# Group 3's scatters, its ranks, and the buffers of the first routed blocks

### What is the reference?

```python
def _moe_ref(x, domain_probs, w1, w2):          # 4 experts, F = 1024
    p = domain_probs / (domain_probs.sum(-1, keepdims=True) + 1e-09)
    for e in range(E):
        h = np.maximum(x @ w1[e], 0.0)
        out += p[:, e:e + 1] * (h @ w2[e])
...
def _moe2_ref(x, w_gate, w_noise, noise, w1, w2):   # 8 experts, F = 1024
    logits = x @ w_gate
    noise_scale = np.log1p(np.exp(x @ w_noise))
    noisy_logits = logits + noise_scale * noise
    top2 = np.argpartition(-noisy_logits, 2, axis=1)[:, :2]
    ...
    for e in range(E):
        for k in range(2):
            mask = top2[:, k] == e
            h = np.maximum(x[mask] @ w1[e], 0.0)
            out[mask] += top2_w[mask, k, None] * (h @ w2[e])
```

### What was edited?

It touches the seam between domain and routed experts:

- GpSimd, expert 1's first piece: the scatter of group 3 now stands between the rounding and the subtraction; before, it stood ahead of the second piece's rounding. The third piece waits for block 0's output in place of block 1's first hidden half.
- TensorE: group 3's transposes and logits stand one pass later in block 0; group 3's ranks stand between the two halves of block 1's first product, not behind it; block 0's output passes, block 1's h transposes, block 1's output passes and block 2's x transposes are interleaved.
- Block 0's h is split into buffers of its own, and block 1's output goes to a PSUM bank of its own.
- ScalarE takes these in a matching order: softplus of group 3 ahead of block 0's second relu, block 1's h ahead of block 0's output, block 2's x ahead of block 1's output.

```diff
--- before.py
+++ after.py
@@ -823,6 +823,7 @@
         sh = tail("h", [P, F])
         shh, shl = (tail(f"h{c}", [P, FK, P], F32R) for c in "hl")
         sy = tail("y", [P, DM])
+        s0hh, s0hl = (m.at(f"sl_first_h{c}", [P, FK, P], F32R, m.x + 22528 + 4096 * n) for n, c in enumerate("hl"))
         w1v = w1b.rearrange("e (g c p) f -> (e g) p c f", p=P, g=2)
         w2v = w2b.rearrange("e (g c p) d -> (e g) p c d", p=P, g=2)
 
@@ -1054,17 +1055,17 @@
                         pool.wait_ge(multiplied, TG * KC)
                     else:
                         pool.wait_ge(raw_next[piece % 2], d * 32 + (16 * (piece // 2) - 32 + 16 * (piece % 2)))
-                    if isinstance(d, int) and d == 1 and piece == 1:
-                        pool.wait_ge(place_ready, 3)
-                        scatter(3)
                     if isinstance(d, int) and d == 1 and piece == 2:
-                        pool.wait_ge(sh_ready, 2)
+                        pool.wait_ge(sy_ready, 1)
                     pool.wait_ge(e_split, d * 8 + 2 * piece)
                     rounded(pool, one, high[:, at], raw[piece % 2][:]).then_inc(e_split, 1)
                     if piece < 3:
                         load_piece(d, piece + 1)
                     elif not last:
                         load_piece(d + 1, 0)
+                    if isinstance(d, int) and d == 1 and piece == 0:
+                        pool.wait_ge(place_ready, 3)
+                        scatter(3)
                     pool.wait_ge(e_split, d * 8 + (2 * piece + 1))
                     pool.tensor_tensor(low[:, at], raw[piece % 2][:], f(high[:, at]), ALU.subtract).then_inc(e_split, 1)
 
@@ -1271,12 +1272,9 @@
 
             def expert_hidden(n):
 
-                if isinstance(n, int) and n < 2:
-                    par = 0
-                else:
-                    e = pe.value_load(table[0:1, 0, bass.ds(n, 1)], min_val=0, max_val=E2 - 1)
-                    par = pe.value_load(table[0:1, 1, bass.ds(n, 1)], min_val=0, max_val=1)
-                    pe.wait_ge(e_split, e * 8 + 4)
+                e = pe.value_load(table[0:1, 0, bass.ds(n, 1)], min_val=0, max_val=E2 - 1)
+                par = pe.value_load(table[0:1, 1, bass.ds(n, 1)], min_val=0, max_val=1)
+                pe.wait_ge(e_split, e * 8 + 4)
                 pe.wait_ge(x_lo, n + 1)
                 pe.wait_ge(sh_taken, n * 2)
                 for half in range(2):
@@ -1304,49 +1302,61 @@
                         mm = pe.transpose(ps_t[:, half, c * P:(c + 1) * P], sh[:, at:at + P], ident[:])
                     mm.then_inc(sh_turned, 1)
 
+            def out_pass(n, k, par):
+                high, low = (s0hh, s0hl) if isinstance(n, int) and n == 0 else (shh, shl)
+                to = psQ[0] if isinstance(n, int) and n == 1 else ps_y
+                a, w = ((high, e2h), (high, e2l), (low, e2h))[k]
+                for c in range(FK):
+                    mm = pe.matmul(to[:], a[:, c, :], weight_at(w, par, c // 4 * 4096 + c % 4 * DM),
+                                   start=k + c == 0, stop=k == 2 and c == FK - 1)
+                if k == 2:
+                    mm.then_inc(sy_ready, 1)
+
             def expert_out(n):
 
-                if isinstance(n, int) and n < 2:
-                    par = 0
-                    pe.wait_ge(first_w2_lo, 2)
-                else:
-                    e = pe.value_load(table[0:1, 0, bass.ds(n, 1)], min_val=0, max_val=E2 - 1)
-                    par = pe.value_load(table[0:1, 1, bass.ds(n, 1)], min_val=0, max_val=1)
-                    pe.wait_ge(e_split, e * 8 + 8)
+                e = pe.value_load(table[0:1, 0, bass.ds(n, 1)], min_val=0, max_val=E2 - 1)
+                par = pe.value_load(table[0:1, 1, bass.ds(n, 1)], min_val=0, max_val=1)
+                pe.wait_ge(e_split, e * 8 + 8)
                 pe.wait_ge(sh_lo, n * 2 + 2)
-                if not isinstance(n, int) or n >= 1:
-                    pe.wait_ge(sy_taken, n + 1)
-                for k, (a, w) in enumerate(((shh, e2h), (shh, e2l), (shl, e2h))):
-                    for c in range(FK):
-                        mm = pe.matmul(ps_y[:], a[:, c, :], weight_at(w, par, c // 4 * 4096 + c % 4 * DM),
-                                       start=k + c == 0, stop=k == 2 and c == FK - 1)
-                mm.then_inc(sy_ready, 1)
+                pe.wait_ge(sy_taken, n + 1)
+                for k in range(3):
+                    out_pass(n, k, par)
 
             over_experts(pe, body, last)
 
             pe.wait_ge(e_split, 4)
             pe.wait_ge(x_lo, 1)
             hidden_pass(0, 0, 0, 0)
+            hidden_pass(0, 0, 1, 0)
             for c in range(KC):
                 turn(3, c)
-            hidden_pass(0, 0, 1, 0)
-            logits(3, 0)
-            logits(3, 1)
             hidden_pass(0, 0, 2, 0)
-            logits(3, 2)
-            logits(3, 3)
+            for c in range(KC):
+                logits(3, c)
             hidden_pass(0, 1, 0, 0)
             turn_back(3)
             hidden_pass(0, 1, 1, 0)
             hidden_pass(0, 1, 2, 0)
             turn_h(0)
             turn_x(1)
-            expert_hidden(1)
+            pe.wait_ge(x_lo, 2)
+            pe.wait_ge(sh_taken, 2)
+            for k in range(3):
+                hidden_pass(1, 0, k, 0)
             rank(2)
-            expert_out(0)
+            for k in range(3):
+                hidden_pass(1, 1, k, 0)
+            pe.wait_ge(first_w2_lo, 2)
+            pe.wait_ge(sh_lo, 2)
+            out_pass(0, 0, 0)
+            out_pass(0, 1, 0)
             turn_h(1)
-            expert_out(1)
+            out_pass(0, 2, 0)
+            pe.wait_ge(sh_lo, 4)
+            out_pass(1, 0, 0)
+            out_pass(1, 1, 0)
             turn_x(2)
+            out_pass(1, 2, 0)
             pe.wait_ge(tables_ready, 1)
             expert_hidden(2)
             turn_x(3)
@@ -1389,6 +1399,7 @@
                 act.activation(lgT[:], psQ[g % 2][0:4 * E2, 0:HALF], ACT.Copy).then_inc(taken, 1)
 
             def softplus(b):
+
                 t0, n = BATCHES[b]
                 act.wait_ge(magnitude_ready, b + 1)
                 act.activation(t[1][:, 0:n, :], t[0][:, 0:n, :], ACT.Exp, scale=-1.0).then_inc(exp_ready, 1)
@@ -1447,14 +1458,16 @@
             def slot_h_high(n):
                 for half in range(2):
                     act.wait_ge(sh_turned, n * 2 + (half + 1))
-                    act.activation(shh[:, half * 4:(half + 1) * 4, :].rearrange("p c t -> p (c t)"), ps_t[:, half, :],
+                    to = s0hh if isinstance(n, int) and n == 0 else shh
+                    act.activation(to[:, half * 4:(half + 1) * 4, :].rearrange("p c t -> p (c t)"), ps_t[:, half, :],
                                    ACT.Copy).then_inc(sh_hi, 1)
 
             def take_y(n):
                 act.wait_ge(sy_ready, n + 1)
                 if not isinstance(n, int) or n >= 1:
                     act.wait_ge(y_written, n * 16)
-                act.activation(sy[:], ps_y[:], ACT.Copy).then_inc(sy_taken, 1)
+                src = psQ[0] if isinstance(n, int) and n == 1 else ps_y
+                act.activation(sy[:], src[:], ACT.Copy).then_inc(sy_taken, 1)
                 act.wait_ge(sy_taken, n + 2)
                 act.dma_start(ys[bass.ds(n * P, P), :], sy[:]).then_inc(y_written, 16)
 
@@ -1464,16 +1477,16 @@
                 x_high(3, c)
             relu_half(0, 0)
             take_logits(3)
+            softplus(2)
             relu_half(0, 1)
-            softplus(2)
             slot_x_high(1)
             slot_h_high(0)
             take_ratio(2)
             relu(1)
+            slot_h_high(1)
             take_y(0)
-            slot_h_high(1)
+            slot_x_high(2)
             take_y(1)
-            slot_x_high(2)
             act.wait_ge(tables_ready, 1)
             relu(2)
             slot_x_high(3)
@@ -1743,11 +1756,12 @@
                                   f(high[:].rearrange("p c t -> p (c t)")), ALU.subtract).then_inc(x_lo, 1)
 
             def slot_h_low(n):
+                high, to = (s0hh, s0hl) if isinstance(n, int) and n == 0 else (shh, shl)
                 for half in range(2):
                     dve.wait_ge(sh_hi, n * 2 + (half + 1))
                     at = (slice(None), slice(half * 4, (half + 1) * 4), slice(None))
-                    dve.tensor_tensor(shl[at].rearrange("p c t -> p (c t)"), ps_t[:, half, :],
-                                      f(shh[at].rearrange("p c t -> p (c t)")), ALU.subtract).then_inc(sh_lo, 1)
+                    dve.tensor_tensor(to[at].rearrange("p c t -> p (c t)"), ps_t[:, half, :],
+                                      f(high[at].rearrange("p c t -> p (c t)")), ALU.subtract).then_inc(sh_lo, 1)
 
             slot_x_low(0)
             gather(E - 1, G_ALL - 1, TG - 1, 0, PAST[-1])
```

### What does the profiler show before the change?

One profiled execution on the slowest core, in us unless ns is written; L12 is line 12 of the kernel. 1 busy time (PEld: TensorE's weight loads), 2 busy tenths in 40 slices (PEclk: granted clock), 3 DMA queues, 4 the chain that ended last, 5 costly groups with the idle time before them and its releaser, 6 DMA issues.

```text
span 1256.3 us, 19748 instructions
## 1 busy us (share of the span) xinstructions
PE 1180.2 (94%) x6254; PEld 1038.7 (83%) x6255; DVE 535.7 (43%) x1153; ACT 419.5 (33%) x855; POOL 585.7 (47%) x294
## 2 busy tenths in 40 slices
PE   5999999996999999999999999997899999999991
PEld 4888888985999999999999998985678888888871
DVE  5999999995222222222222223446341111111112
ACT  2888888884111111111111112222122222222222
POOL 4255454445542222213040405035785996996713
PEclk9999999998999999999999999998899999999996
DMA  4333333230963131221000101023443443443426
GB/s 121 75 94 80 80 90 92 68 108 20 392 234 148 47 110 65 89 116 56 11 33 33 34 34 68 1 109 126 156 137 109 143 153 134 146 144 131 129 91 209
DMA packets 49643, 132.42 MB, mean 105 GB/s; under 512 B 6720, under 2 KB 12864, under 8 KB 46528
## 3 DMA queue, kind: packets, MB, share of 16 engines
q1 hardware_dynamic: 34384, 83.62, 21.0%
q0 software_dynamic: 11184, 40.90, 9.6%
q10 hardware_dynamic: 4032, 7.34, 1.6%
HBM read 73.77 MB, written 44.30 MB: 94 GB/s over the span
## 4 chain that ended last, share of the span: by engine, by line
PE 70%; DVE 2%; POOL 1%; ACT 1%; DMA 1%; issue 1%; ACTq 0%; POOLq 0%; DVEq 0%
PE m_psH L1101 21%; PE m_psY L1118 21%; PE sl_psH L1267 12%; PE sl_psY L1321 12%; PE sl_psT L1304 2%; PE sl_psX L1294 1%; POOL m_raw L1088 1%; PE rt_psQ L1154 0%; DMA m_rest<-sorted_y,rt_level 0%; DVE rt_level L1677 0%; DVE rt_u L1579 0%; PE rt_psX L1142 0%; DVE rt_levelf L1674 0%; DVE sl_hl L1749 0%; POOL m_rest L1088 0%
## 5 line engine op out<-in xcount | busy, mean ns | idle before, releaser
L1369 ACT ACTIVATE m_hh<-m_psH 128x384 fp32r<-128x384 f32 x128 | 63.0, 492 | 442.7 <-PE m_psH L1101 442.7
L1101 PE MATMUL m_psH<-x,m_w1h 128*128 128x384 f32 x1024 | 200.8, 337 | 4.4 <-PEq L131 4.4
L1101 PEld LDWEIGHTS m_psH<-x,m_w1h 128*128 128x128 f32 x1024 | 180.9, 189 | 7.1 <-issue 4.7
L1510 DVE SCALAR_TENSOR_TENSOR m_hl<-m_psH,m_hh 128x384 fp32r<-128x384 f32 x128 | 71.4, 558 | 203.7 <-ACT m_hh L1369 203.7
L1521 DVE SCALAR_TENSOR_TENSOR acc<-m_psY,m_gates,acc 128x512 f32<-128x512 f32 x84 | 63.0, 750 | 146.6 <-PE m_psY L1118 145.6
L91 POOL TENSOR_TENSOR m_w1h<-m_w1raw,one 128x2048 fp32r<-128x2048 f32 x8 | 28.8, 3601 | 190.1 <-PE m_psH L1101 176.7
L1101 PE MATMUL m_psH<-x,m_w1l 128*128 128x384 f32 x512 | 110.0, 336 | 0.0
L1118 PE MATMUL m_psY<-m_w2h,m_hh 128*128 128x512 f32 x384 | 103.9, 392 | 0.0
L1118 PE MATMUL m_psY<-m_w2l,m_hh 128*128 128x512 f32 x384 | 103.3, 391 | 0.0
L1118 PE MATMUL m_psY<-m_w2h,m_hl 128*128 128x512 f32 x384 | 102.9, 390 | 0.0
L370 POOL TENSOR_TENSOR acc<-olow,rnorm 64x384 f32 (+1 forms) x32 | 32.3, 1008 | 144.5 <-DVE olow L677 144.5
(11 more groups left out here) (243 smaller groups left out, 2218.6 us busy)
## 6 DMA issues: line engine op xcount, KB each, us to landing
m_raw<-in_moe_w POOLq DMA_DIRECT2D x27, 1024.0 KB, 5.8
sorted_x<-zero SPq DMA_DIRECT2D x6, 4096.0 KB, 16.9
m_w1raw<-in_moe_w SPq DMA_DIRECT2D x8, 1024.0 KB, 5.0
m_w2raw<-in_moe_w SPq DMA_DIRECT2D x8, 1024.0 KB, 6.4
sl_xrow<-sorted_x SPq DMA_DIRECT2D x28, 256.0 KB, 2.7
sorted_y<-sl_y ACTq DMA_DIRECT2D x28, 256.0 KB, 2.0
k<-kN SPq DMA_DIRECT2D x32, 192.0 KB
m_raw<-in_moe_w SPq DMA_DIRECT2D x5, 1024.0 KB, 5.1
```

Source lines behind the costliest of these rows:

```text
L1101: mm = pe.matmul(psH[fc % 2][:, 0:HALF], w[u][:, c, fc * P:(fc + 1) * P], x[:, b * KC + c, cols], start=n + c == 0, stop=n == 2 and c == K ...
L1369: act.activation(hh[g % 2][:, fc, :], psH[fc % 2][:, 0:HALF], ACT.Relu).then_inc(h_hi, 1)
L1510: dve.scalar_tensor_tensor(hl[g % 2][:, fc, :], psH[fc % 2][:, 0:HALF], 0.0, f(hh[g % 2][:, fc, :]), ALU.max, ALU.subtract).then_inc(h_lo, 1)
```

### How long did it take before?

| what | value |
|---|---|
| time, median of 3 runs | 1257.29 us (1256.64 to 1258.45) |
| profiled execution: time, span | 1257.86 us, 1256.3 us |
| PE, DVE, ACT, POOL busy | 94%, 43%, 33%, 47% of the span |
| share of PE in the chain that ended last | 70%, of it the first and second routed products 12% each |
| granted PE clock, 850 to 862, 862 to 875, 875 to 890, 890 to 905, 905 to 920 us | 1.00, 0.81, 0.93, 0.77, 1.00 |
| 24 matmuls of one product of a block, in the chain: block 1 first, block 1 second, block 2 first | 7.68, 7.30, 7.34 us |
| the same in the blocks from 936 us on | 5.49 or 5.50 us |
| PE busy in 940 to 980, 980 to 1020, 1060 to 1100, 1100 to 1200 us | all of each |

### What happened to the run time?

The edit cost 0.58% of the run time.

The changed kernel is slower. Seven executions took 1260.36 to 1268.87 us, median 1264.56, against 1256.64 us for the kernel before: ratio 1.0058, 95% interval 1.0036 to 1.0081. Timed a second time it took 1262.1 to 1267.97 us, median 1266.25, against 1255.27: ratio 1.0086, interval 1.0061 to 1.0110: 0.6 and 0.9%, both clear of the noise. The forecast was 1244.5 us.

The account below looks back on a forecast made before the run. TensorE was taken to bound the kernel; block 2 starting 11 us earlier plus some 2 us from its clock made about 13 us off 1257.3, forecast 1244.5 us, range 1239 to 1251.

Parts of the forecast that it names:

- the first wait: TensorE's 7.24 us idle before block 1, put down to GpSimd's subtraction; block 1 should start about 5 us earlier.
- the next waits: TensorE's idle 2.25 us before block 1's second product and 2.17 us before block 2, most of it to be removed.
- the 887 forecast: Block 2's x transposes were to come near 887 us, held by its rows, and its first matmul near 889.
- near 872.5: Group 3's scatters, at 883.09 us before, were to come at about 872.5 us.
- 13 had been forecast: Block 2's first matmul 11 us earlier, plus some 2 us from a higher clock in block 2.
- some 20 us: Total loss at the seam between domain and routed experts, TensorE's gaps and low clock together.
- nothing is given back: After the seam no gain is lost, since GpSimd finishes expert 1's weights earlier too.
- a shift of the first blocks moving the end one for one: After the seam TensorE runs block after block without a gap, so earlier first routed blocks end the kernel equally earlier.
- The rival I named: Group 3's places come no earlier, the 4.51 us subtraction delays expert 1's weights: about 1261 us; slower given 0.05.
- the 13 argued: Whole gain forecast for the kernel: about 13 us off 1257.3 us.

### Why was the prediction wrong?

**The main cause: a chain of small VectorE operations that nothing near it needs was stalled behind GpSimd and held block 4.** The chain is the row ordering: 17 operations that work out where each token's two result rows lie, needed only by the gather at the end of the kernel, but standing between block 3's splits and block 4's x in VectorE's program. The change brought it 11.5 us forward with the first routed blocks (898.73 in place of 910.21 us), but GpSimd's splitting of the second half of expert 1's weights only 2.6 us (899.09 in place of 901.68), so more of that splitting stood beside it. It needs 3.9 us when GpSimd stands still, and lasted 19 to 31 us in four traces (12.45 us before), and TensorE stood idle 7.9 to 19.6 us ahead of block 4 (1.01 us before). Cut into six parts behind later blocks' splits, it left a kernel of 1246.4 us (ratio to the kernel before 0.9925, 0.9906 to 0.9945), against 1264.6 and 1266.3 us in the two timings of the changed one; the same cut of the kernel before changed nothing (ratio 0.9995, 0.9985 to 1.0006). With the row ordering at its old place and GpSimd held until it was done, it took 3.9 us and the kernel 1252.3 us, though the weights now came later. The first of these changes shows that the row ordering holds block 4, the last that GpSimd's splitting is what stalls it.

**Right: the first wait was GpSimd's subtraction.** I had said that a VectorE operation of 4.99 us, ending just with GpSimd's subtraction, was behind the 7.24 us wait ahead of block 1, and that putting the scatters first would bring block 1 about 5 us forward. The operation took 0.39 us and block 1 came 5.4 us earlier, counted from block 0 (13.96 in place of 19.39 us).

**Right in kind, a little too large: the next waits.** I had expected block 2 about 11 us earlier, held by its rows, and some 2 us more from its clock. It came 9.1 us earlier counted from block 0 (37.40 in place of 46.48), with 1.55 us of wait for the rows. Its transposes came at 887.79 us, close to the 887 forecast, but partly by luck: the scatters began at 874.64 us and not near 872.5, and the load of the rows took 2.6 us and not 4.0. Block 1's first half still ran at a low clock, ahead of the ranks that the scatters wait for: in the chain its 12 matmuls took 5.49 us, which 24 take later. The clock from 875 to 905 us was full, as expected, block 2's first product took 5.48 us in place of 7.34, and block 3 came 10.9 us earlier, where 13 had been forecast. (The gaps and the slow matmuls that I had put at some 20 us add up to 17.5 by their own rows; the sum did not use it.)

**Wrong: "nothing is given back", a shift of the first blocks moving the end one for one.** That step held only if each later wait moved with the blocks. It put what block 4 would wait at nothing more than before, and there 6.9 us or more of the 11 gained by block 3 were lost: counted from block 0, block 4 began 0.1 to 4.0 us earlier than before in three traced executions and 7.8 us later in the fourth. The row ordering had been close to the path already: before the change it was 12.45 us long, two of its operations were stalled, for 3.49 and 5.10 us, and it ended 1 us too late for TensorE. I had seen the same kind of stall and priced it at the seam alone. Brought forward, the chain lost the quiet place that its tail had: GpSimd had waited 2.41 us there for block 2's output, and that output now came early enough (done at 910.11 in place of 921.70 us), so GpSimd went on to the next expert's weights after 0.29 us. In the four traces each gap of 0.15 to 1.9 us let one or more small operations through, and the next one waited to the end of an instruction of 3.6 or 4.6 us.

**Then the clock.** Behind the gap TensorE ran low again: in the execution of 1260.36 us the granted clock was 0.80 and 0.81 from 905 to 920 and from 920 to 940 us (1.00 in both before), four matmuls took 2.07 us and then 1.07, that is 1.2 GHz and then 2.4, and block 4's first product took 7.96 us in the chain where 5.5 is usual. From block 4's start to the end the four traced executions took 1.6 to 3.6 us longer than the kernel before. In the execution of 1264.71 us, block 3's output came 9.5 us later than before, counted from block 0; block 0 itself began 2.6 us earlier, and the difference, 6.9, is the 6.8 us by which the span is longer (1263.1 and 1256.3).

**The rival I named did not happen.** It was that group 3's places come no earlier, so that GpSimd's subtraction, now behind the scatters, delays expert 1's weights. The places came 7.9 us earlier (874.19 in place of 882.12), the scatters 8.5 us, and expert 1's weights were done at 917.66 us (913.16 + 4.50) in place of 920.27. Without the row ordering in the way the change is worth about 10 us and not the 13 argued: 1246.4 us, against 1256.3 us for the kernel before, timed with it.

The Trainium skill, page "SBUF — State Buffer", section "Who interferes with whom", says that VectorE and GpSimd share one pair of ports, that the one that issues first gets it for its whole instruction and the other blocks fully, that copies, casts and tensor-scalar operations can contend for it, that operations with two inputs in SBUF do so with a GpSimd instruction that reads SBUF, and that on Trainium2 reductions (tensor_reduce) never do. On which operations are stalled the traces agree: TENSOR_SCALAR, CAST and TENSOR_TENSOR from SBUF were stalled to the end of GpSimd's instruction; a TENSOR_REDUCE at 899.31 us ran in 0.35 us within one that lasted from 899.09 to 902.74, and the subtraction that makes x's low half, with one of its inputs in PSUM, took 0.68 or 0.69 us throughout the seam. That the first one keeps the ports they do not bear out: by the recorded starts the CAST of 5.15 us began at 903.02 us, 0.50 us before the GpSimd subtraction that it ended with, and it was the CAST that was stalled. GpSimd was issuing a transfer at that moment; whether that has to do with it, no run here shows.

What stays open: the changed kernel's executions took 1253.97 to 1268.87 us, 13 in all. Which stalls an execution meets varied, and in the four that were traced block 4 follows the row ordering; but block 0's start varied too, from 849.48 to 852.87 us, and only one of the four (1264.71 us) lies near the medians, so how much of the spread is the row ordering's is not shown. The two shortest executions were taken on one occasion, on another chip than the second timing, and the kernel before took 1254.39 us there: on that occasion little or nothing was lost. What shifts the gaps between GpSimd's instructions from one execution to the next (their waits for weights varied) was not tried.

### What carries over to other kernels?

Before bringing a stretch forward, list what each engine has in its program just ahead of the next thing that the bottleneck needs, and ask which of it could be done later: work that only the end of the kernel uses does not belong between two blocks of the loop. A chain of small VectorE operations beside a GpSimd that works almost without pause was priced here not by its own 3.9 us but by up to one GpSimd instruction for every gap it missed, 2.3 to 5.2 us each; look for VectorE operations that are long for their size and end with a GpSimd one. A wait that is removed on one engine can be the gap in which another did its work.

### What was not expected of the hardware?

Operations on 128 x 12 elements, which take 0.17 us, took 3.45 to 5.15 us in the row ordering; 3.9 us of work became 31.0 in one execution, about eight times. GpSimd's scatters, in contrast, did not stall VectorE: while six of them were issued (874.64 to 882.08 us in the changed kernel's execution of 1260.36 us), the operations that make the tables took 0.13 to 0.49 us each, as in the timeline of DVE:

```profile
876.37 0.44 DVE L1662 TENSOR_TENSOR rt_past<-rt_end,rt_count 128x272 f32<-128x272 f32 x1
...
879.83 0.23 DVE L1677 TENSOR_SCALAR rt_ends<-rt_end 1x8 int32<-1x8 f32 x1
```
